# Turning the tokens between two expert layers: VectorE blocks and 192 small moves, or TensorE transposes

### Which function is being tuned?

```python
# attention with 4 sink keys and a window of 128, B=2, H=8, S=768, D=64
x = attention(q, k, v)                  # as (1536, 512)
# first layer: 4 experts, 512 -> 1024 -> 512
p = domain_probs / (domain_probs.sum(-1, keepdims=True) + 1e-09)
y = np.zeros((1536, 512))
for e in range(4):
    y += p[:, e:e + 1] * (np.maximum(x @ w1[e], 0.0) @ w2[e])
# second layer: 512 -> 2048 -> 512
h = y @ w_in
return (h * np.cos(h)) @ w_out
```

### What does the change do?

The turn is made by TensorE. At the end of the down part of each of steps 8, 9, 10, 16, 17, 18, two tiles of `acc` are transposed, four 128x128 transposes against the identity for each, into the PSUM banks 6 and 7; VectorE then copies each bank into `x_t`. The VectorE transposes into `t_sum`, the 192 moves and their semaphores are gone. 48 transposes and 12 copies of 128x512 are new.

```diff
-    TURN_AT = (FIRST[1], FIRST[2])
-    MOVES = 32
+    TURN_AT = {0: FIRST[1], 1: FIRST[2]}
...
+    def turned_tiles(s):
+        for g, at in TURN_AT.items():
+            if at <= s < at + 3:
+                return [(g, 2 * (s - at)), (g, 2 * (s - at) + 1)]
+        return []
...
+        x2_bank = (bank[6], bank[7])
...
-            def place_squares(g, m):
-                sp.wait_ge(squares_turned, g * TPB + 2 * m + 2)
-                for n in (2 * m, 2 * m + 1):
-                    src = square_slots(m)[:, n % 2]
-                    for a in range(4):
-                        at = n * P + 32 * a
-                        for q in range(4):
-                            sp.dma_start(x_t[32 * q:32 * q + 32, g, :, at:at + 32], src[32 * a:32 * a + 32, q])                                .then_inc(x2_landed[g][m], 16)
...
-            def turn_squares(g, m):
-                dve.wait_ge(down_kept, TPB * FIRST[g + 1])
+            def keep_turned(s, i):
+                g, n = turned_tiles(s)[i]
+                dve.wait_ge(x2_turned, turned_before(s) + i + 1)
                 dve.wait_ge(x_lo_ready, lows_before(g + 2, 0))
...
-                for i in range(2):
-                    tile = acc[:, g * TPB + 2 * m + i]
-                    nc.vector.transpose(square_slots(m)[:, i], tile.rearrange("p (k q s) -> p q k s", k=KC, q=4))                        .then_inc(squares_turned, 1)
+                nc.vector.tensor_copy(x_t[:, g, :, n * P:(n + 1) * P],
+                                      x2_bank[i][:].rearrange("p (k s) -> p k s", k=KC)).then_inc(x2_ready, 1)
...
                 for k in range(TPB):
                     keep_down(s, k)
...
+                for i in range(len(turned_tiles(s))):
+                    keep_turned(s, i)
...
+            def turn_down(s, i):
+                g, n = turned_tiles(s)[i]
+                pe.wait_ge(down_kept, TPB * s + (5 if i else 2))
+                for c in range(KC):
+                    last = nc.tensor.transpose(x2_bank[i][:, c * P:(c + 1) * P],
+                                               acc[:, g * TPB + n, c * P:(c + 1) * P], ident[:])
+                last.then_inc(x2_turned, 1)
...
                 for k in range(TPB):
                     down(s, k, 1)
+                for i in range(len(turned_tiles(s))):
+                    turn_down(s, i)
```

More of the change, by code:

```diff
@@ L93, in closes, with turned_before @@
         return s + 1 in FIRST
[L95 to L101, removed]
+    def turned_tiles(s):
[3 more added lines that the diff above has]
+        return []
+    def turned_before(s):
+        return sum(len(turned_tiles(n)) for n in range(s))
     with ExitStack() as ctx:
@@ L174, in program @@
         down_bank = (bank[2], bank[6], bank[0], bank[1], bank[7], bank[3])
-        squares = t_sum[:].rearrange("p n d s -> p (n d s)")
+        x2_bank = (bank[6], bank[7])
         q_landed = [sem(f"q_landed{i}") for i in range(2)]
@@ L250, in program @@
         down_kept = sem("down_kept")
-        squares_turned = sem("squares_turned")
-        x2_landed = [[sem(f"x2_landed{g}_{m}") for m in range(TPB // 2)] for g in range(2)]
+        x2_turned = sem("x2_turned")
+        x2_ready = sem("x2_ready")
         def later(t):
@@ L361, in c_source @@
                     21: side_bank[i][:, 0:HALF], 22: sum_bank[i][:, 0:HALF]}[c]
-        def square_slots(m):
-            at = m % 2 * 2 * DM
-            return squares[:, at:at + 2 * DM].rearrange("p (n q k s) -> p n q k s", n=2, q=4, k=KC)
         def quarter_of(n):
@@ L500, in _ @@
                 load_first(s)
-                for g, m in turned_pairs(s - 2):
-                    if turned_late(s - 2):
-                        place_squares(g, m)
                 load_second(s)
-                for g, m in turned_pairs(s - 1):
-                    if not turned_late(s - 1):
-                        place_squares(g, m)
                 if s == FIRST[3] + 1:
@@ L654, in second_lo @@
                     .then_inc(w2_lo_ready, 1)
-            def wait_squares(g):
-                for m in range(TPB // 2):
-                    pool.wait_ge(x2_landed[g][m], 16 * MOVES)
             def sum_tokens(b, n):
@@ L671, in sum_tokens @@
                     else:
-                        wait_squares(b - 2)
+                        pool.wait_ge(x2_ready, TPB * (b - 1))
                     if b >= 1:
@@ L833, in tokens_hi @@
                 else:
-                    for m in range(TPB // 2):
-                        act.wait_ge(x2_landed[b - 2][m], 16 * MOVES)
+                    act.wait_ge(x2_ready, TPB * (b - 1))
                 if b >= 1:
@@ L1217, in keep_down @@
                 kept_one.then_inc(down_kept, 1)
-            def turn_squares(g, m):
-                dve.wait_ge(down_kept, TPB * FIRST[g + 1])
+            def keep_turned(s, i):
+                g, n = turned_tiles(s)[i]
+                dve.wait_ge(x2_turned, turned_before(s) + i + 1)
                 dve.wait_ge(x_lo_ready, lows_before(g + 2, 0))
-                dve.wait_ge(x_lo_ready_pool, pool_lows_before(g + 2, 0))
-                if m >= 2:
-                    dve.wait_ge(x2_landed[g][m - 2], 16 * MOVES)
-                for i in range(2):
-                    tile = acc[:, g * TPB + 2 * m + i]
-                    nc.vector.transpose(square_slots(m)[:, i], tile.rearrange("p (k q s) -> p q k s", k=KC, q=4))                        .then_inc(squares_turned, 1)
+                if g:
+                    dve.wait_ge(x_lo_ready_pool, pool_lows_before(g + 1, 0))
+                nc.vector.tensor_copy(x_t[:, g, :, n * P:(n + 1) * P],
+                                      x2_bank[i][:].rearrange("p (k s) -> p k s", k=KC)).then_inc(x2_ready, 1)
             dve.wait_ge(probs_steps, 4)
@@ L1233, in _ @@
                 n = 8 * (s - FIRST[2])
-                if not turned_late(s):
-                    for g, m in turned_pairs(s):
-                        turn_squares(g, m)
                 add_11(a)
@@ L1288, in _ @@
                         tokens_lo(block_of(s) + 1, i)
-                if turned_late(s):
-                    for g, m in turned_pairs(s):
-                        turn_squares(g, m)
                 for k in range(TPB):
```

### What did one profiled run look like?

One profiled execution on the slowest core, in us unless ns is written; L12 is line 12 of the kernel. 1 busy time (PEld: TensorE's weight loads), 2 busy tenths in 40 slices (PEclk: granted clock), 3 DMA queues, 4 the chain that ended last, 5 costly groups with the idle time before them and its releaser, 6 DMA issues.

```text
span 833.6 us, 13731 instructions
## 1 busy us (share of the span) xinstructions
PE 825.8 (99%) x4542; PEld 738.2 (89%) x4542; DVE 453.6 (54%) x939; ACT 456.9 (55%) x984; POOL 558.6 (67%) x424
## 2 busy tenths in 40 slices
PE   8999999999999999999999999999999999999998
PEld 6777988988988998998998998998998998998996
DVE  5888723433433437543433333348767759756755
ACT  7688633433423425523523523526867868866963
POOL 4789996475475878575565565978385399685450
PEclk9999999999999999999999999999999999999999
DMA  9874231221131130342231121121123430520102
GB/s 208 181 179 136 78 130 44 79 96 41 67 101 47 56 101 6 114 115 71 69 110 51 51 101 51 51 101 50 52 64 76 125 116 2 178 101 30 73 1 77
DMA packets 100901, 70.46 MB, mean 85 GB/s; under 512 B 68352, under 2 KB 74592, under 8 KB 100832
## 3 DMA queue, kind: packets, MB, share of 16 engines
q1 hardware_dynamic: 100832, 69.58, 28.4%
HBM read 62.96 MB, written 3.19 MB: 79 GB/s over the span
## 4 chain that ended last, share of the span: by engine, by line
PE 94%; DMA 2%; DVE 2%; issue 1%; ACT 1%; SPq 0%; POOL 0%; ACTq 0%; POOLq 0%; DVEq 0%
PE scores L1460 11%; PE scores L1464 11%; PE scores L1462 11%; PE scores L1492 10%; PE scores L1490 10%; PE scores L1488 10%; PE bank L1490 5%; PE bank L1492 5%; PE bank L1488 5%; PE bank L1460 3%; PE bank L1462 3%; PE bank L1464 3%; PE bank L1402 1%; PE scores L1367 1%; PE bank L1378 1%
## 5 line engine op out<-in xcount | busy, mean ns | idle before, releaser
L646 POOL TENSOR_TENSOR w_lo<-w_raw,w_hi 128x512 fp32r<-128x512 f32 x96 | 129.0, 1355 | 138.8 <-ACT w_hi L812 138.8
L1460 PE MATMUL scores<-x_hi,w_hi 128*128 128x384 f32 x528 | 177.2, 336 | 0.3 <-DVE neg_max L1056 0.2
L1464 PE MATMUL scores<-x_hi,w_lo 128*128 128x384 f32 x528 | 176.8, 335 | 0.0
L1462 PE MATMUL scores<-x_lo,w_hi 128*128 128x384 f32 x528 | 176.6, 334 | 0.0
L653 POOL TENSOR_TENSOR w_lo<-w_raw,w_hi 128x1024 fp32r<-128x1024 f32 x48 | 116.2, 2429 | 65.3 <-ACT w_hi L822 65.3
L822 ACT ACTIVATE w_hi<-w_raw 128x1024 fp32r<-128x1024 f32 x48 | 50.8, 1059 | 190.2 <-PE scores L1492 188.8
L1492 PE MATMUL scores<-w_hi,h_lo 128*128 128x512 f32 x384 | 149.8, 390 | 0.0
L1490 PE MATMUL scores<-w_lo,h_hi 128*128 128x512 f32 x384 | 149.7, 390 | 0.0
L1488 PE MATMUL scores<-w_hi,h_hi 128*128 128x512 f32 x384 | 149.4, 389 | 0.0
L1215 DVE SCALAR_TENSOR_TENSOR acc<-scores,probs,acc 128x512 f32<-128x512 f32 x56 | 41.8, 749 | 116.5 <-PE scores L1492 116.5
L1460 PEld LDWEIGHTS scores<-x_hi,w_hi 128*128 128x128 f32 x528 | 99.1, 188 | 2.2 <-issue 0.9
(11 more groups left out here) (129 smaller groups left out, 1541.5 us busy)
## 6 DMA issues: line engine op xcount, KB each, us to landing
w_raw<-in_moe_w_dram SPq DMA_DIRECT2D x30, 1024.0 KB, 5.2
w_raw<-in_moe_w_in_dram SPq DMA_DIRECT2D x8, 1024.0 KB, 5.1
w_raw<-in_moe_w_out_dram SPq DMA_DIRECT2D x8, 1024.0 KB, 5.5
v_nat<-in_v_dram SPq DMA_DIRECT2D x12, 256.0 KB, 3.6
norm<-routing_dram SPq DMA_DIRECT2D x24, 128.0 KB, 3.2
x_t<-t_sum SPq DMA_DIRECT2D x192, 16.0 KB, 1.9
out_dram<-acc SPq DMA_DIRECT2D x12, 256.0 KB, 4.1
k_nat<-in_k_dram SPq DMA_DIRECT2D x11, 256.0 KB, 4.0
```

The costliest lines, as they stand in the source:

```text
L646: nc.gpsimd.tensor_tensor(w1_slots(w1_lo, h % 2, part), w1_part(h % 2, part), w1_slots(w1_hi, h % 2, part).bitcast(F32), ALU.subtract)\
L1460: nc.tensor.matmul(target[:, 0:HALF], w1_hi[:, i, slot, d], x_hi[:, n - 1, d], start=first and d == 0, stop=False, skip_group_check=True)
L1462: nc.tensor.matmul(target[:, 0:HALF], w1_hi[:, i, slot, d], x_lo[:, n - 1, d], start=False, stop=False, skip_group_check=True)
L1464: last = nc.tensor.matmul(target[:, 0:HALF], w1_lo[:, i, slot, d], x_hi[:, n - 1, d], start=False, stop=d == 1, skip_group_check=True)
```

### How fast was the old version?

| what | value |
|---|---|
| median of 3 runs | 835.11 us |
| time of the profiled execution | 835.3 us |
| its span | 833.6 us |
| TensorE matmul (PE) busy | 825.8 us, 99% |
| VectorE (DVE) busy | 453.6 us, 54% |
| ScalarE (ACT) busy | 456.9 us, 55% |
| GpSimd (POOL) busy | 558.6 us, 67% |
| granted TensorE clock | 1.00 |
| moves x_t<-t_sum | 192 of 16 KB, issued from 338.7 to 678 us, 1.9 us to landing |
| chain that ended last | PE 94%, DMA 2%, DVE 2% |

### Faster or slower?

The kernel now needs 0.7% more time.

The kernel after takes 841.09 us, the median of five runs (840.3 to 843.23), against 835.3 us for the kernel before in the same comparison (five runs, 834.55 to 836.6). The ratio is 1.007 with a 95% interval of 1.0053 to 1.0087: slower, by 4.4 to 7.3 us. The profiled execution took 839.94 us with a span of 838.2 us.

What follows compares the result with a forecast made beforehand. TensorE, busy 99% of the span, was taken to bound the touched steps. Removed work gives back about nothing, 12 transpose groups x 0.45 = 5.4 us, new waits 0 to 1 us: 835.1 + 5.4 = 840.5 us, range 838.8 to 842.2 us.

Steps and rivals of the forecast that it cites:

- TensorE bounds the steps, so what is added there is on the path: In all steps the change touches, TensorE is busy 99% of the span, idle 0.0 us before down matmuls; 5.4 us added.
- Taking the moves and the VectorE transposes away gives back nothing: Steps with 32 moves (30.98 us) and without (30.97 us): the old turning does not stall TensorE; removal saves about nothing.
- Four transposes cost 0.44 to 0.49 us: On TensorE at the step ends: each group of four transposes adds about 0.45 us, twelve groups 5.4 us.
- New waits of 0 to 1 us: Waits for banks 6 and 7, the VectorE copies and the later second-token transposes: together 0 to 1 us.
- The way to a time that is not slower: Gated steps 16 to 18: moves cost TensorE, transposes fit drains, 834.5 us; chances faster 0.02, within 0.2% 0.03.

### Why was the prediction right?

It forecast 840.5 us (838.8 to 842.2) and slower; measured were 841.09 us against 835.3 us, a ratio of 1.007 (1.0053 to 1.0087).

The main cause of the slower time is the 48 added transposes' own time on TensorE, which is busy for 99% of the span and has no idle time at the places where they were put. They start 0.109 us apart, eight at the end of each of six steps, and such a step grew from 30.97 to 31.85 us, which makes 5.3 us for the six. With the transposes alone left out of the new kernel, its waits and copies kept, the time was 835.34 us, 0.9989 of the kernel before (0.9975 to 1.0003).

Point by point:

- **TensorE bounds the steps, so what is added there is on the path.** Right. With each transpose issued twice the kernel took 845.83 us, 1.0117 of the kernel before (1.0094 to 1.0139), and the six steps went to 32.71 us, another 0.86 us each. From the end of attention to the end of the span the profiles show 722.5 us before, 727.9 us with 48 transposes and 733.1 us with 96: twice the transposes, twice the loss.
- **Taking the moves and the VectorE transposes away gives back nothing.** Right. It was read from two steps of the profile before, one with 32 moves and one without, which were equal to 0.01 us. With the whole turning taken out of the old kernel and nothing in its place the ratio was 1.0003 (0.9989 to 1.0016). The moves did hold up the weight loads behind them in the queue, by up to 16.6 us, but TensorE's steps were as long with them as without. On VectorE a block transpose of 128x512 (687 ns) gave way to a copy from PSUM of the same size (681 ns), so that engine gained nothing either.
- **Four transposes cost 0.44 to 0.49 us, from the distance between groups in attention; twelve groups make 5.4 us.** Right, slightly high: in place a group of four cost half of 0.88 us, 0.44 us, and all twelve 5.3 us. The term was taken from the distance between starts. One transpose lasts 272 ns, and 48 x 0.272 = 13.1 us would have been wrong by a factor of 2.5, because most of that time overlaps with the next one. The measured medians are 5.8 us apart, and the interval of that difference, 4.4 to 7.3 us, holds the 5.3 us.
- **New waits of 0 to 1 us.** They were zero. The first transpose starts 0.23 us after the last down matmul, as the next step's first matmul did before, and the kernel that keeps the waits and the copies but leaves out the transposes has steps of 30.97 us.
- **The way to a time that is not slower, moves that secretly cost TensorE and transposes that slip into drains.** Neither exists here. In the kernel before, the steps 16 to 18, which this concerned, last 30.95 to 30.98 us, as long as steps without moves, and the prediction had looked only at steps of the first layer. Adding the 48 transposes to the old kernel, moves and all, took 841.86 us, 1.0057 of it (1.0038 to 1.0076): the transposes find no gap to slip into.

The Trainium skill, in "TensorE: Matmul & The Clock Gate", Part 4 (PE-mode transpose), puts a 128x128 transpose at about 275 ns in one kernel's context (its figure beside that is for bf16, here the data are float32), says that most of it is access latency, and that a VectorE copy must follow since the output goes to PSUM. This case's trace agrees in the duration (272 ns) and has such copies (12, of 681 ns); what the duration consists of, no run here shows. What a transpose takes from a TensorE that is never idle is not that duration but 0.109 us.

What the change bought, 192 fewer moves and a queue free of 21 us blocks, was real but lay wholly off the critical path.

### What carries over to other kernels?

When one engine is busy for 99% of the span and waits for nothing in the stretch concerned, moving work onto it costs its full issue distance, however slow and clumsy the old way on other engines and queues looks. That moving work off it pays back as much was not tried here beyond undoing this change. Before calling off-path work costly, compare two stretches of the same kernel with and without it: here two step lengths (30.98 us with 32 moves, 30.97 us without) gave that term before anything was built, and the runs bore it out. Size an added TensorE instruction by the distance between starts in the timeline, not by its mean duration.

### What did the runs show of the hardware that was not expected?

A transpose of 128x128 costs more of TensorE than its 128 columns suggest. In attention, matmuls of the same 128 columns against a stationary tile of 64 columns start 0.055 us apart, (1.10 - 0.28) / 15 from this row of the kernel before's timeline:

```profile
20.52 1.10 PE L1402 MATMUL bank<-weights_t,v_nat 128*64 128x128 f32 x16
```

The transposes, with 128 stationary columns and a weight load each, start 0.109 us apart. This is not peculiar to transposes: ordinary matmuls of 128 columns against a stationary tile of 128 columns, also in attention, start (0.64 - 0.28) / 3 = 0.12 us apart:

```profile
30.27 0.64 PE L1416 MATMUL bank<-sink_t,v_sink 96*128 96x128 f32 x4
```

So the distance goes with the width of the stationary tile in these three rows, which points to the weight load. It stays an inference: the rows differ in other ways too (the matmuls of 0.055 us write the two halves of the output partitions in turn, and the last row has another float32 type in the program), and no run varied the width alone. The granted clock stayed at 1.00, the 2.4 GHz level, in the profile of the kernel with 16 transposes in a row as in that of the kernel before.
